# Probabilities times values as plain float32 matmuls, in two halves of the array

### Which function is being tuned?

```python
def _attn_ref(q, k, v, centroids):
    ...
    mask = q_assign[:, :, :, None] == k_assign[:, :, None, :]
    scores = scale * np.matmul(q, k.transpose(0, 1, 3, 2))
    scores = np.where(mask, scores, -1000000000.0)
    scores = scores - np.max(scores, axis=-1, keepdims=True)
    attn = np.exp(scores)
    attn = attn / (np.sum(attn, axis=-1, keepdims=True) + 1e-09)
    return np.matmul(attn, v).astype(np.float32)

def reference(**kwargs):
    ...
    attn_out = _attn_ref(**attn_kwargs)
    x = np.ascontiguousarray(attn_out.transpose(0, 2, 1, 3)).reshape(B * S, H * D)
    x = _moe_ref(x=x, **moe_kwargs)
    return _moe2_ref(x=x, **moe2_kwargs)
```

### What was edited?

The parts are dropped. The turned probabilities are kept once, as plain float32: ScalarE copies the first bank (key tiles 0 to 2), VectorE the second (key tiles 3 to 5). The values are used as loaded, 64 columns stationary, and the product is plain float32. Even key tiles write the partitions 0 to 63 of the accumulator, odd ones the partitions 64 to 127, so each goes through its own 64 columns of the array; the sum of the two halves is made where the sum of the parts was made. GpSimd's split of the values is gone, and a buffer of values is loaded again once the product with it is done. A wait on the transposes is added before the exponential.

```diff
@@ -154,7 +154,6 @@
         attn = ExitStack()
         qk = [sb(f"qk{h}", [P, QT, 2 * AUG + D], at=attn) for h in range(2)]
         vals = [sb(f"vals{h}", [P, QT, D], at=attn) for h in range(2)]
-        v_parts = [sb(f"v_parts{h}", [P, QT, 2, D], F32R, at=attn) for h in range(2)]
         qkT = sb("qkT", [P, S], at=attn)
 
         q_top = [sb(f"q_top{h}", [AUG, S], F32R, at=attn) for h in range(2)]
...
@@ -162,8 +161,7 @@
         q_hl = [sb(f"q_hl{h}", [P, S], F32R, at=attn) for h in range(2)]
         k_lh = [sb(f"k_lh{h}", [P, S], F32R, at=attn) for h in range(2)]
         probs = sb("probs", [P, 2, S], at=attn)
-        probsT_hi = sb("probsT_hi", [P, 2, QT, HALF], F32R, at=attn)
-        probsT_lo = sb("probsT_lo", [P, 2, QT, HALF], F32R, at=attn)
+        probsT = sb("probsT", [P, 2, QT, HALF], at=attn)
         outT = [sb(f"outT{h}", [P, S], at=attn) for h in range(2)]
         out_low = sb("out_low", [P, HT, D], at=attn)
         out_sum = sb("out_sum", [P, 2, HT, D], at=attn)
...
@@ -224,12 +222,10 @@
         s_negmax = sem("negmax_ready")
         s_probs = sem("probs_ready")
         s_ptp = sem("probsT_in_psum")
-        s_pth = sem("probsT_high_ready")
-        s_ptl = sem("probsT_low_ready")
+        s_pta = sem("probsT_copied_by_act")
+        s_ptd = sem("probsT_copied_by_dve")
         s_top = sem("qkT_high_ready")
         s_dup = sem("qkT_high_doubled")
-        s_vsp = sem("v_parts_ready")
-        s_vhi = sem("v_high_ready")
         s_olow = sem("out_low_copied")
         s_osum = sem("out_parts_summed")
         s_pv = sem("outT_in_psum")
...
@@ -447,13 +443,13 @@
 
                 sp.wait_ge(s_mfull, HEADUSES if first else USES * u + (PROLOGUE + FIRST_USES - USES - 3))
                 load_qk(0, 2 * u + 2)
-                sp.wait_ge(s_vsp, 2 * u + 1)
+                sp.wait_ge(s_pv, 4 * u + 2 + 2)
                 load_v(0, 2 * u + 2)
                 sp.wait_ge(s_mfull, PROLOGUE + 6 if first else USES * u + (PROLOGUE + FIRST_USES - USES + 6))
                 load_qk(1, 2 * u + 3)
                 if not first:
                     store_x(u - 1)
-                sp.wait_ge(s_vsp, 2 * u + 2)
+                sp.wait_ge(s_pv, 4 * u + 4 + 2)
                 load_v(1, 2 * u + 3)
 
             next_pair(0)
...
@@ -512,18 +508,6 @@
 
             pool.wait_ge(s_zero, 1)
 
-            def split_v(h, head, count):
-                pool.wait_ge(s_v[h], 16 * (count + 1))
-                if not isinstance(count, int) or count:
-
-                    pool.wait_ge(s_pv, 4 * count - 2 + 2 * h + 2)
-                pool.tensor_tensor(v_parts[h][:, :, 0, :], vals[h][:],
-                                   zeros[:, 0:QT * D].rearrange("p (t d) -> p t d", t=QT), ALU.add).then_inc(s_vhi, 1)
-                pool.wait_ge(s_vhi, head + 1)
-                pool.tensor_tensor(v_parts[h][:, :, 1, :], vals[h][:], v_parts[h][:, :, 0, :].bitcast(F32),
-                                   ALU.subtract).then_inc(s_vsp, 1)
-                pool.wait_ge(s_vsp, head + 1)
-
             def double_high(h, head):
 
 
...
@@ -556,16 +540,13 @@
                     pool.tensor_tensor(dst, dst, gl_head[:, half], ALU.add).then_inc(s_gladd, 1)
 
             double_high(0, 0)
-            split_v(0, 0, 0)
 
             def pair(u, last):
                 double_high(1, 2 * u + 1)
-                split_v(1, 2 * u + 1, u)
                 if not isinstance(u, int) or u:
                     scale_outputs(1, u - 1)
                 if not last:
                     double_high(0, 2 * u + 2)
-                    split_v(0, 2 * u + 2, u + 1)
                 scale_outputs(0, u)
 
             pair(0, False)
...
@@ -674,10 +655,9 @@
             def outputs(h, g, part):
 
                 for kt in range(2 * part, 2 * part + 2):
-                    for n, probsT in enumerate((probsT_hi, probsT_lo)):
-                        mm = pe.matmul(pv_bank[:, 0:HALF], v_parts[h][:, kt].rearrange("p s d -> p (s d)"),
-                                       probsT[:, g % 2, kt, :], start=(kt == 0 and n == 0),
-                                       stop=(kt == QT - 1 and n == 1))
+                    to = slice((kt % 2) * D, (kt % 2 + 1) * D)
+                    mm = pe.matmul(pv_bank[to, 0:HALF], vals[h][:, kt, :], probsT[:, g % 2, kt, :],
+                                   start=(kt < 2), stop=(kt >= QT - 2))
                 return mm
 
             misc_use(FIRST_HEAD)
...
@@ -699,7 +679,10 @@
                     misc_use(m1)
 
                     for bank in range(2):
-                        pe.wait_ge(s_ptl, 2 * (SLOTS * u + i) + bank + 1)
+                        if bank == 0:
+                            pe.wait_ge(s_pta, SLOTS * u + i + 1)
+                        else:
+                            pe.wait_ge(s_ptd, SLOTS * u + i + 1)
                         for kt in range(HT):
                             mm = pe.transpose(pt_bank[:, bank, kt * P:(kt + 1) * P],
                                               probs[:, i % 2, (bank * HT + kt) * P:(bank * HT + kt + 1) * P], ident)
...
@@ -718,8 +701,9 @@
             def half_outputs(u, g, part):
                 if part == 0:
 
-                    pe.wait_ge(s_ptl, 2 * (SLOTS * u + HT * (g + 1)) + 2)
-                    pe.wait_ge(s_vsp, 2 * u + g // 2 + 1)
+                    pe.wait_ge(s_pta, SLOTS * u + HT * (g + 1) + 1)
+                    pe.wait_ge(s_ptd, SLOTS * u + HT * (g + 1) + 1)
+                    pe.wait_ge(s_v[g // 2], 16 * (u + 1))
 
                     pe.wait_ge(s_outT, 4 * u + g + 1)
                 mm = outputs(g // 2, g, part)
...
@@ -898,6 +882,8 @@
             def softmax_exp(u, i):
                 n = i if u is None else SLOTS * u + i
                 act.wait_ge(s_negmax, n + 1)
+                if not isinstance(n, int) or n >= 2:
+                    act.wait_ge(s_ptp, 2 * n - 2)
                 act.activation(probs[:, i % 2, :].rearrange("p (a n) -> p a n", a=2), score_bank(i), ACT.Exp,
                                bias=negmax[:, i % 2:i % 2 + 1],
                                accum_out=sums[:, i % SLOTS:i % SLOTS + 1]).then_inc(s_probs, 1)
...
@@ -920,12 +906,9 @@
                     misc_copy(m1)
 
                     act.wait_ge(s_pv, 4 * u + i // HT + 1)
-                    for bank in range(2):
-                        act.wait_ge(s_ptp, 2 * (SLOTS * u + i) + bank + 1)
-                        act.copy(probsT_hi[:, (i // HT) % 2, bank * HT:(bank + 1) * HT,
-                                           (i % HT) * P:(i % HT + 1) * P],
-                                 pt_bank[:, bank, 0:HALF].rearrange("p (k q) -> p k q", k=HT)
-                                 ).then_inc(s_pth, 1)
+                    act.wait_ge(s_ptp, 2 * (SLOTS * u + i) + 1)
+                    act.copy(probsT[:, (i // HT) % 2, 0:HT, (i % HT) * P:(i % HT + 1) * P],
+                             pt_bank[:, 0, 0:HALF].rearrange("p (k q) -> p k q", k=HT)).then_inc(s_pta, 1)
                     misc_copy(m2)
                     if i % HT == HT - 1:
                         if i >= HT:
...
@@ -1073,7 +1056,8 @@
                     ins = dve.tensor_copy(centT[part, b * H:(b + 1) * H, half * C:(half + 1) * C],
                                           misc[part, 0:P].rearrange("p (h c) -> p h c", h=H))
                 ins.then_inc(s_cblk, 1)
-            dve.sem_inc(s_ptl, 2)
+            dve.sem_inc(s_ptd, 1)
+            dve.sem_inc(s_pta, 1)
             dve.sem_inc(s_outT, 1)
             dve.sem_inc(s_osum, 1)
             dve.sem_inc(s_xpair, 2)
...
@@ -1167,12 +1151,10 @@
                     misc_step(m1)
                     if more_scores(u, i + 2) and late(i):
                         row_max(u, i + 2)
-                    for bank in range(2):
-                        dve.wait_ge(s_pth, 2 * (SLOTS * u + i) + bank + 1)
-                        at = (slice(None), g % 2, slice(bank * HT, (bank + 1) * HT),
-                              slice((i % HT) * P, (i % HT + 1) * P))
-                        dve.tensor_tensor(probsT_lo[at], pt_bank[:, bank, 0:HALF].rearrange("p (k q) -> p k q", k=HT),
-                                          probsT_hi[at].bitcast(F32), ALU.subtract).then_inc(s_ptl, 1)
+                    dve.wait_ge(s_pv, 4 * u + i // HT + 1)
+                    dve.wait_ge(s_ptp, 2 * (SLOTS * u + i) + 2)
+                    dve.tensor_copy(probsT[:, g % 2, HT:QT, (i % HT) * P:(i % HT + 1) * P],
+                                    pt_bank[:, 1, 0:HALF].rearrange("p (k q) -> p k q", k=HT)).then_inc(s_ptd, 1)
                     misc_step(m2)
                     if m2 and m2[0][2] == CL:
                         mark_clusters(*m2[0][:2])
```

### Where does the old version spend its time?

How to read it: one execution, slowest core, us unless ns; L and a number is a source line. 1 busy time by engine, 2 the same in 40 slices (tenths; PEclk the granted TensorE clock), 3 DMA queues, 4 the chain that set the end, 5 groups by cost and what they waited for, 6 DMA issues and landing times.

```text
span 1070.5 us, 19796 instructions
## 1 busy us (share of the span) xinstructions
PE 969.8 (91%) x6613; PEld 890.6 (83%) x6613; DVE 643.5 (60%) x1055; ACT 509.8 (48%) x937; POOL 181.3 (17%) x214
## 2 busy tenths in 40 slices
PE   5899899899898179999999999999999499999998
PEld 4788788788887179898999989899888399999997
DVE  4888878888886766565666666566656433233322
ACT  3677677676675255454555444455455211111111
POOL 2232232233232001111111010111110301110100
PEclk9999999999999579999999999999999699999999
DMA  5122122122100396666676666666764401110100
GB/s 119 31 52 53 44 51 51 44 49 54 44 1 16 114 314 215 216 217 229 221 235 222 216 220 222 216 235 221 211 192 181 137 21 59 59 49 10 59 20 20
DMA packets 133207, 132.21 MB, mean 124 GB/s; under 512 B 58176, under 2 KB 103360, under 8 KB 133184
## 3 DMA queue, kind: packets, MB, share of 16 engines
q1 hardware_dynamic: 125488, 105.70, 31.9%
q0 software_dynamic: 7696, 26.22, 7.3%
HBM read 115.64 MB, written 16.25 MB: 123 GB/s over the span
## 4 chain that ended last, share of the span: by engine, by line
PE 70%; DVE 10%; DMA 9%; issue 6%; ACT 2%; POOL 2%; SPq 0%; DVEq 0%; ACTq 0%; POOLq 0%
PE ps L761 16%; PE ps L763 16%; PE ps L762 16%; PE ps L678 5%; PE ps L704 5%; DMA x_in<-x,row_token 5%; DMA expert_out<-y_sb 3%; PE ps L661 2%; PE ps L641 2%; PE ps L754 2%; PE ps L668 1%; PE ps L651 1%; PE ps L670 1%; PE ps L652 1%; DVE probsT_lo L1174 1%
## 5 line engine op out<-in xcount | busy, mean ns | idle before, releaser
L1283 DVE TENSOR_TENSOR w_lo<-raw,w_hi 128x1024 fp32r<-128x1024 f32 x152 | 186.0, 1225 | 110.8 <-ACT w_hi L959 110.7
L959 ACT CAST w_hi<-raw 128x1024 fp32r<-128x1024 f32 x152 | 158.7, 1046 | 90.8 <-PE ps L763 86.5
L761 PE MATMUL ps<-xT_hi,w_hi 128*128 128x256 f32 x608 | 174.2, 287 | 5.5 <-ACT hT_hi L986 3.5
L762 PE MATMUL ps<-xT_lo,w_hi 128*128 128x256 f32 x608 | 173.9, 286 | 0.0
L763 PE MATMUL ps<-xT_hi,w_lo 128*128 128x256 f32 x608 | 173.8, 286 | 0.0
L761 PE MATMUL ps<-xT_hi,ffn_w_hi 128*128 128x256 f32 x432 | 123.5, 286 | 3.5 <-DVE xT_lo L1352 1.8
L761 PEld LDWEIGHTS ps<-xT_hi,w_hi 128*128 128x128 f32 x608 | 118.7, 195 | 6.9 <-ACT hT_hi L986 3.6
L762 PE MATMUL ps<-xT_lo,ffn_w_hi 128*128 128x256 f32 x432 | 123.0, 285 | 0.0
L763 PE MATMUL ps<-xT_hi,ffn_w_lo 128*128 128x256 f32 x432 | 122.9, 285 | 0.0
L761 PE MATMUL ps<-w_hi,hT_hi 128*128 128x512 f32 x304 | 120.1, 395 | 0.0
L762 PEld LDWEIGHTS ps<-xT_lo,w_hi 128*128 128x128 f32 x608 | 118.7, 195 | 0.7
(11 more groups left out here) (161 smaller groups left out, 1914.0 us busy)
## 6 DMA issues: line engine op xcount, KB each, us to landing
raw<-in_moe_w SPq DMA_DIRECT2D x152, 512.0 KB, 3.6
expert_out<-y_sb POOLq DMA_DIRECT2D x19, 512.0 KB, 3.4
qk<-in_q SPq DMA_DIRECT2D x32, 192.0 KB, 3.0
f_raw<-in_ffn_w SPq DMA_DIRECT2D x3, 1536.0 KB, 6.5
qk<-in_k SPq DMA_DIRECT2D x16, 192.0 KB, 3.2
vals<-in_v SPq DMA_DIRECT2D x16, 192.0 KB, 2.8
x<-x_pair SPq DMA_DIRECT2D x8, 384.0 KB, 2.7
out<-y_sb SPq DMA_DIRECT2D x6, 512.0 KB, 2.7
```

The lines of the kernel that those rows point to most:

```text
L761: pe.matmul(dst, a_hi, b_hi, start=first, stop=False)
L762: pe.matmul(dst, a_hi, b_lo, start=False, stop=False)
L959: act.copy(w_part(0, c), raw[:, c, :]).then_inc(s_split_a, 1)
L1283: dve.tensor_tensor(w_part(1, c), raw[:, c, :], w_part(0, c).bitcast(F32), ALU.subtract).then_inc(s_split_d, 1)
```

### How long did it take before?

| what | value |
|---|---|
| time, median of 3 runs | 1071.62 us (1071.06 to 1072.6) |
| span of the profiled execution (the only time that it has) | 1070.5 us |
| TensorE matmuls busy | 969.8 us, 91% of the span |
| VectorE busy | 643.5 us, 60% |
| ScalarE busy | 509.8 us, 48% |
| GpSimd busy | 181.3 us, 17% |
| from 60 to 370 us (nearly all within the slots): TensorE, VectorE, ScalarE, GpSimd busy | 262.29, 249.33, 208.31, 88.41 us of 310 |
| granted TensorE clock, mean of the span; from 60 to 370 us | 0.973; 0.96 |

### Did it help?

The kernel needs nearly the same time, 0.49% more.

The changed kernel took 1077.1 us (median of 11 runs, 1074.59 to 1080.12), the kernel before 1072.0 us beside it (11 runs, 1068.12 to 1074.53). The ratio is 1.0049, with a 95% interval of 1.0032 to 1.0066: slower by about 5 us. The forecast was 1083 us, 11 us slower, so the direction held, and the loss was less than half of that forecast.

What follows compares the result with a forecast made beforehand. The prediction took TensorE to bound the attention slots: 1072 us, plus 28 for the partly overlapped product, minus 15 of waits, gave 1085, taken as 1083 us. Range 1052 to 1112 us; slower by over 0.2% had 0.62.

Steps and rivals of the forecast that it cites:

- The cost of one pass: Attention product on TensorE: a plain float32 matmul is two instructions, each 0.33 us for 384 columns, from transposes' 0.11 us.
- The overlap of the halves: Product's four instructions in a slot: in-order starts let only the middle two overlap, 0.99 us a slot, +28 us.
- fully overlapped passes: Product in the attention slots: array halves working side by side throughout, 0.66 us a slot, -4 us in all.
- strongest case for a faster kernel: Attention slots: halves overlap throughout and 15 us of waits go, 1053 us; faster by over 0.2% given 0.32.
- The waits given back: TensorE's attention waits, mostly for VectorE's low parts of queries and keys: 15 of 24 us back, at most 22.
- Longer products hide more of it: TensorE's attention slots: the longer product hides more of the waits, within the 15 us expected back.
- The sum: Whole kernel: 1072 + 28 - 15 = 1085 us, taken as 1083 us.
- Later loads: Loads of values, queries and keys in the attention start later but still slots ahead of their use.

### Why the prediction gave the right direction and twice the loss

The main cause of the slowdown is TensorE's time for the product of probabilities and values. With that product alone changed, and copies and splits as they were, the kernel took 1090.4 us against 1073.1, and a head 21.38 us against 20.40: +15.7 us for 16 heads. The leaner copies gave 7.7 us of it back (alone: 1066.8 us, 19.92 us a head). Together that is +8 us for 16 heads, and +5 us were measured in all.

**The cost of one pass: right.** The prediction said that a plain float32 matmul of 384 columns is two instructions, or passes, of 0.33 us each, from the transposes' 0.11 us for 128 columns. In a kernel whose product ran over all 128 columns of the array four of them took 1.29 us, 0.32 each; float32r takes 0.18. The extrapolation from a transpose was luck as much as reason, since those rows could not tell moving columns from the load of the stationary ones. The Trainium skill, "FP8 and Floating Point Precision", section "TensorE Precision Notes", says that true float32 takes four passes through the array; the trace agrees, as two instructions of 0.32 us last nearly as long as four float32r ones of 0.18.

**The overlap of the halves: the step that failed.** "The engine takes instructions in order, and both passes of the even tile come first; then only the middle two can overlap, 3 x 0.33 = 0.99 us, +28 us." That was the prediction. Instead the halves overlapped throughout: the passes started two at a time, and the four took 0.80 us, 0.19 less than the 0.99 forecast, which is 18 us over 96 slots. With both key tiles of four of a head's six slots put into one half, those took 1.44 us, and each head grew by just the 4 x 0.64 us that this makes. In a kernel that did six passes of the lower half and then six of the upper in one slot, the twelve took 2.78 us where starts in program order would need 3.5, and by the starts the seventh instruction ran beside the third. The engine held back instructions that waited for a busy half and started one behind them. This is the larger part of why the loss was smaller than forecast. The Trainium skill, "TensorEngine Tiling (Array Packing)", section "Key Properties", says that different tiles can run weight loads and matmuls in parallel; the trace agrees, with two passes started together at 211.17 us and the other two at 211.54 and 211.55.

**What the half width costs around the product: missed.** The prediction priced fully overlapped passes at 0.66 us, a saving of 4 us in all. They took 0.80, and the instruction behind them was often late too: the first score matmul took 0.37 us where the others take 0.18, the centroid product 1.47 us where it had taken 1.27. With the product over the full width the transpose behind it took 0.11 us, behind the half-width burst 0.26, and 0.16 us a slot came back around the bursts. The same section of the Trainium skill says that changing the tiling mode drains the engine; those rows agree. With the product alone changed a head lost 0.98 us, 0.60 of it in six bursts that are 0.10 us longer and the rest behind them. So even with the best overlap the new product is dearer than four float32r matmuls. The prediction's strongest case for a faster kernel, full overlap with 15 us of waits gone (1053 us), could not come about.

**The waits given back: half of what was said.** The prediction expected 15 of 24 us. Only the wait for the low part of the queries shrank, 14.9 to 7.7 us; the one for the keys (5.8 to 5.7 us) and the one for the summed outputs (3.5 and 3.5 us) did not. In the chain of waits VectorE's work on the probabilities stood ahead of the low part of the queries alone. "Longer products hide more of it" was hardly true either: with the product alone changed the query wait went from 14.9 to 13.9 us.

**The sum.** The prediction put +28 - 15 = +13 us for the attention, entered as +11. The steady heads give +15.7 - 7.7 = +8. Both terms were too large by about two, and the errors partly cancelled. With the true 0.80 us in place of 0.99 and nothing else changed, its own sum would have been +10 - 15 = -5 us, a faster kernel; so the right direction was partly luck, owed to the cost behind the bursts that it did not have and the waits that it took too high. The 3 us between +8 and the measured +5 are not found in the steady heads. The first heads start up to 3 us earlier or later from one profile to another. And the first expert tile behind the attention took 23.4 and 20.3 us in two profiles of the kernel before and 17.9 and 18.0 us in two of the changed one, at a granted clock of 0.50 for 14.1, 9.4, 7.0 and 8.2 us of it. How much of that belongs to the change and how much to the executions is open. The two parts run alone leave the same doubt: +17.3 and -6.3 us by their medians make +11, and the whole change measured +5.

**The remaining parts.** Later loads cost nothing: TensorE has no wait for them in the attention of the changed kernel. Dropping GpSimd's split of the values was worth nothing: with it kept in the changed kernel a head took 20.91 us against 20.90.

### What carries over to other kernels?

Two half-width plain float32 matmuls side by side cost 0.80 us where four full-width float32r matmuls of the same number of columns cost 0.70, so packing the array repays the slower type but does not beat it, least of all in short bursts among full-width work. Price such a burst with what stands behind it, and alternate the halves in program order. Work taken off other engines is worth only the waits that it stood ahead of: 80 us less work on VectorE and ScalarE gave TensorE back 7.7 us, and 32 us less on GpSimd gave nothing. If the precision allows it, dropping a term was worth more here than changing how it is computed: with the new copies, and the product of the low part of the probabilities left out, the kernel took 1050.6 us against 1073.9, where the copies alone took 1066.8 against 1073.1.

### What was not expected of the hardware?

- TensorE starts a matmul for an idle half of the array ahead of earlier ones that wait for the busy half, within limits: with six passes of the lower half and then six of the upper in the program, the first upper one started beside the third lower one. The records don't name the half, so this is read from counts and starts. The Trainium skill, "TensorE: Matmul & The Clock Gate", section "The mechanism", has matmuls start strictly in order; 12 passes in 2.78 us, where order would need 3.5, speak against that for different column halves. The limit was seen in this one order only.
- A half-width burst among full-width work loses about 0.16 us inside (0.80 us for two stages of 0.32, 2.09 for six) and, against the same passes over the full width, about 0.16 us behind: the next full-width instruction took 0.37 us in place of 0.18, or 0.26 in place of 0.11.
- Spreading beats packing here: all six key tiles in one burst took 2.09 us in place of three times 0.80, and yet the kernel became some 16 us slower than the changed one (ratios to the kernel before of 1.0198 and 1.0049), as TensorE's waits grew from 16.9 to 36 us, the one for the queries from 7.7 to 14.9.
